# Long convolution and two feed-forward layers: forward tables issued earlier and six deep, zeros written two steps sooner, two early sums ahead of each of the last ways back

### What does this kernel compute?

```python
h_filt = (np.maximum(pos_emb @ w1, 0.0) @ w2) * np.exp(-0.01 * pos)[:, None]
u = x * v
y = irfft(rfft(u, n=2 * S, axis=1) * rfft(h_filt, n=2 * S, axis=0), n=2 * S, axis=1)[:, :S, :]
x = x * y                                   # the long convolution, gated
g = np.maximum(x @ moe_w_in, 0.0) ** 2      # layer 1
x = g @ moe_w_out
h = x @ moe2_w_in                           # layer 2
out = (np.maximum(h, 0.0) + alpha * np.minimum(h, 0.0)) @ moe2_w_out
```

### Which lines change?

The forward tables get six buffers instead of five. SP's loop runs one turn longer and does everything but the forward loads one turn later. The zeros are written after step 45 on GpSimd instead of after step 47. PE issues passes 0 and 1 ahead of way back 47 and passes 2 and 3 ahead of way back 48; passes 5 and 4 follow. Passes into banks 4 to 7 wait for all filter copies.

```diff
-    FW, INV = 5, 4
+    FW, INV = 6, 4
     forward, back = carve(FW, 2, P), carve(INV, 2, P)
...
-        for k in range(K_STEPS + 1):
-            load_forward(k + FW)
-            if k >= 1:
+        for step in range(K_STEPS + 2):
+            load_forward(step + FW)
+            if step >= 2:
+                k = step - 1
                 load_back(k - 1 + INV)
                 for q in range(EARLY_GROUPS):
...
-            if k == K_STEPS - 2:
+            if k == K_STEPS - 4:
                 pool.wait_ge(r_hat_done, K_STEPS)
                 nc.gpsimd.memset(zeros, 0.0).then_inc(zeros_ready, 1)
...
             if k >= K_STEPS:
-                first_pass(pe, k - K_STEPS)
+                for h in range(2 * (k - K_STEPS), 2 * (k - K_STEPS) + 2):
+                    first_pass(pe, h)
             if k >= 2:
                 inverse(k - 2)
             if k + 3 < K_STEPS:
                 unit_spectra(k + 3)
-        for h in (2, 3, 5, 4):
+        for h in (5, 4):
             first_pass(pe, h)
...
+        if half_bank(h) >= 4:
+            pe.wait_ge(filt_copied, K_STEPS)
         if half_bank(h) >= 6:
             pe.wait_ge(g_copied, K_STEPS - half_bank(h) % 2)
```

### What does the profiler show before the change?

How to read it: one execution, slowest core, us unless ns; L and a number is a source line. 1 busy time by engine, 2 the same in 40 slices (tenths; PEclk the granted TensorE clock), 3 DMA queues, 4 the chain that set the end, 5 groups by cost and what they waited for, 6 DMA issues and landing times.

```text
span 1402.4 us, 19726 instructions
## 1 busy us (share of the span) xinstructions
PE 1366.0 (97%) x6817; PEld 1146.1 (82%) x6817; DVE 1142.6 (81%) x1448; ACT 1125.0 (80%) x1507; POOL 202.5 (14%) x220
## 2 busy tenths in 40 slices
PE   9998888899999999999999999999999999999998
PEld 8987666698888888888888888888888888888887
DVE  6889998647788788878788888888888888888888
ACT  3677787457788778877888888888888888888887
POOL 4547798720000000000000000000000000000000
PEclk9999999999999999999999999999999999999999
DMA  8535877450001100100000000000000000000000
GB/s 265 179 105 155 278 238 219 127 179 24 27 1 31 31 13 19 31 8 8 8 8 0 8 8 8 8 0 8 8 8 8 1 8 8 8 8 1 8 8 15
DMA packets 46921, 73.11 MB, mean 52 GB/s; under 512 B 4707, under 2 KB 32713, under 8 KB 46073
## 3 DMA queue, kind: packets, MB, share of 16 engines
q1 hardware_dynamic: 44505, 62.01, 14.0%
q10 hardware_dynamic: 2208, 9.99, 2.2%
q0 software_dynamic: 128, 0.02, 0.0%
HBM read 52.70 MB, written 19.23 MB: 51 GB/s over the span
## 4 chain that ended last, share of the span: by engine, by line
PE 86%; DVE 6%; ACT 2%; issue 2%; DMA 2%; POOL 1%; SPq 0%; ACTq 0%; DVEq 0%
PE ps L174 12%; PE ps L176 12%; PE ps L175 12%; PE ps L189 12%; PE ps L191 12%; PE ps L190 12%; PE ps L711 5%; PE ps L825 3%; DMA work<-dft_forward 2%; DVE work L943 2%; DVE work L948 1%; PE ps L694 1%; DVE work L945 1%; PE ps L792 1%; DVE work L949 1%
## 5 line engine op out<-in xcount | busy, mean ns | idle before, releaser
L396 DVE TENSOR_TENSOR g_lo<-stage,g_hi 128x1024 fp32r<-128x1024 f32 (+2 forms) x199 | 238.2, 1197 | 167.3 <-ACT g_hi L299 166.8
L174 PE MATMUL ps<-x_hi,w_hi 128*128 128x512 f32 (+2 forms) x800 | 310.5, 388 | 0.9 <-ACT relu L308 0.4
L189 PE MATMUL ps<-g_hi,w_hi 128*128 128x512 f32 (+2 forms) x800 | 308.9, 386 | 1.8 <-DVE x_lo L372 1.1
L176 PE MATMUL ps<-x_lo,w_hi 128*128 128x512 f32 (+2 forms) x800 | 307.5, 384 | 0.0
L175 PE MATMUL ps<-x_hi,w_lo 128*128 128x512 f32 (+2 forms) x800 | 307.4, 384 | 0.0
L191 PE MATMUL ps<-g_lo,w_hi 128*128 128x512 f32 (+2 forms) x800 | 307.2, 384 | 0.0
L190 PE MATMUL ps<-g_hi,w_lo 128*128 128x512 f32 (+2 forms) x800 | 307.2, 384 | 0.0
L308 ACT ACTIVATE relu<-ps 128x1024 f32<-128x1024 f32 (+2 forms) x200 | 201.6, 1008 | 110.7 <-PE ps L176 107.9
L382 DVE SCALAR_TENSOR_TENSOR stage<-stage,alpha_sb 128x512 f32<-128x512 f32 (+2 forms) x400 | 276.1, 732 | 0.7 <-ACT stage L339 0.6
L339 ACT ACTIVATE stage<-ps,sign_sb 128x512 f32<-128x512 f32 (+2 forms) x400 | 250.9, 672 | 2.4 <-PE ps L176 1.0
L424 DVE TENSOR_TENSOR g_lo<-g,g_hi 128x1024 fp32r<-128x1024 f32 (+2 forms) x200 | 238.9, 1195 | 16.2 <-ACT g_hi L327 16.0
(11 more groups left out here) (66 smaller groups left out, 1250.1 us busy)
## 6 DMA issues: line engine op xcount, KB each, us to landing
g_dram<-work SPq DMA_DIRECT2D x49, 256.0 KB, 2.6
gt<-g_dram SPq DMA_DIRECT2D x12, 784.0 KB
gt<-x_seq SPq DMA_DIRECT2D x32, 196.0 KB
work<-v_seq SPq DMA_DIRECT2D x32, 196.0 KB
work<-dft_forward SPq DMA_DIRECT2D x49, 128.0 KB, 2.9
work<-dft_back SPq DMA_DIRECT2D x49, 128.0 KB, 2.6
x<-x_gate ACTq DMA_DIRECT2D x4, 1560.0 KB, 7.2
out_t<-x SPq DMA_DIRECT2D x23, 256.0 KB, 2.0
```

Source lines behind the costliest of these rows:

```text
L174: nc.tensor.matmul(into[:, c, :t], w_hi[k][:, at], x_hi[layer][:, :t], start=True, stop=False)
L176: last = nc.tensor.matmul(into[:, c, :t], w_hi[k][:, at], x_lo[layer][:, :t], start=False, stop=True)
L189: nc.tensor.matmul(acc[layer][:, :t], w_hi[k][:, at], hi[:, c], start=first, stop=False)
L396: nc.vector.tensor_tensor(lo[:, :, :t], g2[at][:, :, :t], hi[:, :, :t].bitcast(FP32), ALU.subtract).then_inc(g2_lo_ready, 1)
```

### What were the times without the change?

| | us |
|---|---|
| median of 3 runs | 1406.99 (1406.28 to 1414.63) |
| the profiled execution, its own time | 1404.17 |
| its span, first to last instruction | 1402.4 |
| PE busy | 1366.0 (97%) |
| DVE busy | 1142.6 (81%) |
| ACT busy | 1125.0 (80%) |
| POOL busy | 202.5 (14%) |
| granted TensorE clock, mean | 0.996 |

### What was expected?

PE is busy nearly throughout, but VectorE paces the spectral stage, stalled by late forward tables. Table gain 7.2 plus hand-over 3.0 gives 10.2 us: 1394.0 from the profile, 1396.8 from the median, forecast 1395.5 us between, range 1390 to 1402.

### Faster or slower?

Run time went down by 1.1%.

| | before | after |
|---|---|---|
| median of 4 runs, us | 1409.38 (1406.28 to 1414.63) | 1393.63 (1393.34 to 1394.30) |
| profiled execution, own time | 1404.17 | 1393.67 |
| its span | 1402.4 | 1391.8 |
| granted clock, mean | 0.996 | 1.000 |

The ratio is 0.9885 with a 95% interval of 0.9851 to 0.9919: 1.15% faster. Two figures tell different things here. Between the two profiled executions the time fell by 10.5 us, where 10.2 were forecast. Between the medians it fell by 15.8. And the runs, which had spread over 8 us, now lie within 1.

A forecast was written before the change was run, and what follows sets the result against it.

The forecast's parts named there:

- The forward tables: Spectral stage: tables issued two steps sooner, lead 10.6 us against a 7.7 us landing; all 7.2 us of stalls gone.
- the added wait for u_done and the sixth load: SP's queue: the new wait delays nothing and one more table before the loop (0.47 us) delays nothing; cost 0.
- What is late next: Spectral stage: result stores have about 9.7 us to land, tables 10.6; worst case 8.7, so DVE keeps 3.453 us a step.
- the slower rival: Spectral stage: stores fall behind and ScalarE waits for its buffer; 1409.5 us at a landing of 12.5 us; chance 4%.
- The volume bound: DMA beside a gate load: 1560 KB and 392 KB drain at 197 GB/s in 9.9 us; later loads land within 8.7 us.
- Zeros and early sums: Hand-over to the layers: earlier zeros and two early sums bring layer 1's first product 3.0 us sooner, bounds 2.6 to 4.6.
- putting two passes ahead of way back 48 costs 0.6: PE in the hand-over: way back 48 could begin at 266.8 us but starts at 267.4 behind passes 2 and 3.
- The sum: Whole kernel: 7.2 + 3.0 = 10.2 us, taking the profiled execution from 1404.17 to 1394.0 us.
- The step to the median: Whole kernel: forecast set at 1395.5 us, between 1394.0 (from the profiled execution) and 1396.8 (from the median 1406.99).
- more is lost outside the profile than in it: Rival, whole kernel: the median's extra 2.8 us and more are table stalls and go too, 1391.5 us; chance 14%.
- Tables that begin sooner and land no sooner: Rival, spectral stage: full DMA engines keep half of the 7.2 us of stalls, 1399 us; chance 17%.
- A hand-over at half the clock: Rival: PE idles before half-sum 0 and runs the half-sums at 1.2 GHz, their 3.5 us doubling, 1399 us; chance 8%.

The follow-up runs named there:

- six_old_loop: Kernel before with six forward buffers, SP's loop as before; median 1398.67 us (6 runs), ratio 0.9918 to the kernel before.
- five_new_loop: Kernel before with five forward buffers kept and only SP's new loop; median 1400.11 us (9 runs), ratio 0.9945 to the kernel before.
- gate_in_16: Kernel before with the gate loaded in 16 pieces of 390 KB instead of 4 of 1560 KB; median 1401.28 us (10 runs), ratio 0.9965.
- tables_warm: tables_only plus 14 unused products on PE in the idle stretch before pass 0; median 1395.69 us (6 runs), ratio 0.9914 to the kernel before.
- two_then_one: Kernel after with only pass 2 ahead of way back 48, then 3, 5, 4; median 1393.17 us (6 runs), ratio 0.9886 to the kernel before.
- before_warm: Kernel before plus 14 unused products on PE in front of pass 0; median 1402.78 us (12 runs), ratio 0.9964 to the kernel before.
- handover_only: Kernel after with five forward buffers and SP's loop as before; median 1400.65 us (8 runs), ratio 0.9936 to the kernel before.
- one_each: Kernel after with one early sum ahead of each of the last two ways back, zeros still early; median 1394.88 us (6 runs), ratio 0.9908.
- tables_only: Kernel after with zeros and early sums taken back to before, only the table part kept; median 1399.64 us (12 runs), ratio 0.993.

### Why was the prediction right, and where it was not?

The median of 1393.63 us lies in the range, 1.9 us below the point forecast. The two mechanisms, the forward tables and the hand-over, are what the traces show. The way from them to the median was wrong, as told below, and that it ended so near is partly luck.

**The forward tables: right, 7.2 for 7.2.** The pace of 3.453 us held for all 48 steps and the lead was 10.6. So long a lead was not needed: six_old_loop and five_new_loop show that 7.1 or 8.4 us, by parity, is enough. Why a table lands late behind a gate load is argued from gate_in_16 and not shown to the end. That the added wait for u_done and the sixth load cost nothing is shown by five_new_loop and the trace after.

**What is late next: right.** ScalarE's L871 does not wait for a store in the trace after, so the slower rival did not happen; a store's median landing was 2.8 us. The volume bound was worked out with 1000 bytes to the KB, while the rows' KB have 1024 (a 128x512 float32 tile is 256.0). Put right, 152 GB/s are taken, the drain is 10.4 us instead of 9.9, and the bound 9.2 instead of 8.7: still under the 9.7 of the stores. How far the stores are from their limit was not tried. Nor was the argument that a small load is only slowed beside a large one: the table of 204.48, issued 1.2 us behind a gate load, took 7.7 us, and the gate loads themselves have a median of 7.2.

**Zeros and early sums: the mechanism right, the size of one term small.** 3.0 us were forecast, 3.6 measured between the profiled executions. By tables_warm 2.0 of the 3.6 are what the late zeros cost at full clock (16.33 - 14.36), and 1.6 are the low clock behind them (17.95 - 16.33), which the forecast had in it by taking the cold passes of before as they stood. Way back 48 came at 6.03 us after step 48, forecast 6.14. SP's moves for group 0 began at 7.71, forecast 7.86, and ended at 8.92. Then the landing, for which I took GpSimd's 2.0: half-sum 0 started at 264.81, 1.66 us after the moves' end at 263.15. PE waited 0.7 us there, not 1.2. The landing, 0.3 us, is most of the 0.5 us that I was short. That "putting two passes ahead of way back 48 costs 0.6" holds: two_then_one has it 0.67 us sooner.

**The sum: 10.2 for 10.5 between profiled executions. The step to the median: wrong.** I wrote that nothing in the trace says whether the 2.8 us between profile and median is loss of the kind removed, and put the forecast in the middle. All of it was, and more: with the later runs the kernel before has medians of 1407 to 1409, and the kernel after stands at its profiled time. I had put 11.5 us between the medians (1406.99 to 1395.5), and it was 15.8. Of the 4.3 us more, 2.4 come from the base, whose median the fourth run raised from 1406.99 to 1409.38, and 1.9 are the forecast's error. The point half-way between the two was a choice and not a working, so it is luck that it came this near.

What happened is the rival "more is lost outside the profile than in it", right in its direction, with the wrong place. I gave it table stalls. before_warm shows that 4 to 6 us are the clock behind the zeros, and the table stalls are worth about 7 (handover_only, 7.0 above the kernel after). The 14% for that rival, and 0.16 for faster by over 1%, were too low. The trace of before had the hint: a granted clock of 0.66 from 264 us on the earlier trace rows, in an execution that happened to be among the fastest.

**The clock.** I weighed it only for the new wait ahead of half-sum 0, where it did not matter: the clock stayed 1.00 over the wait of 0.7 us, and over those of 0.9 us in one_each. Where it mattered was the wait that the change removes, the 3.46 us of the earlier trace rows, which I did not price for the other executions. The Trainium skill, TensorE: Matmul & The Clock Gate, in Part 1 on the HAM clock gate, says that how many products a kernel runs at the low clock at its start differs from execution to execution. The runs here show the like in the middle of a kernel: a mean clock of 0.991 to 0.999 for one kernel (tables_only). Nor does the length of a wait alone say whether the clock falls. I had read the waits of 2.64 us (0.64 behind it) and 1.46 us (1.00). Two others of the trace of before go the other way about. Behind the wait of 2.27 us that ends at 160.86 the clock falls, behind that of 2.74 us that ends at 235.48 it does not:

```profile
161.00:165.00 4.00, 4.00 (x16) 3.42 (x17) 2.25 (x5) 2.55 (x5) 1.64 (x3) 0.61 0.92 290
...
236.00:246.00 10.00, 9.25 (x60) 7.58 (x60) 8.65 (x15) 7.38 (x15) 7.88 (x10) 1.00 0.55 168
```

**The rivals.** Tables that begin sooner and land no sooner: excluded by the waits after, none of which is for a forward table. A hand-over at half the clock: excluded, the clock is 1.00 there.

### What carries over to other kernels?

An idle stretch of TensorE after which the profile shows a lower granted clock is to be priced twice, once for its length and once for the clock that follows, and the second price varies by run: where runs spread and the mean granted clock spreads with them, look for the longest idle stretch before looking for noise. A load that must arrive on time beside bursts on another queue wants a lead of about the burst's own landing, here 7.2 us; one step more was enough, and either a buffer or an earlier place in the issuing order gave it. Work moved forward to fill a wait pays only when what it waits for has been moved forward too: the second early sum gained 1.3 us behind early zeros and lost behind late ones.

### What did the runs show of the hardware that I had not expected?

TensorE can stay at 1.2 GHz while it is busy all the time: 18 us in the profiled execution of six_old_loop (262 to 280 us, busy 18.0 of 18), against 4 us (264 to 268 us) after the same idle stretch in the execution of the earlier trace rows. Why the one execution got its clock back so much sooner than the other stays open. Fourteen products of ones in the idle stretch keep it at 2.4 GHz in every one of the six runs of tables_warm (0.999 to 1.000).
